# A 64-row product on one half of the TensorE array, two blocks on two halves

## The diff under test

The fifth product of a block no longer multiplies all 128 rows. It takes the 64 rows of the rounded rest alone, and the term of remainder weights x remainder is no longer computed. Block 0 of a step uses rows 0 to 63 of the array, block 1 rows 64 to 127; for that a new tile `a_twin` holds the rounded rest in both halves. The fourth products of both blocks come first, then the two fifth ones. ScalarE makes one more copy for each set of operands, and VectorE's subtraction waits for it and reads `a_twin`.

```diff
+        a_twin = [sb(f"a{n}_twin", [P, TILE], F32R) for n in (1, 2)]
...
             def rest_products(layer, j, ops):
-                rest, w = a_rest[ops], win[layer]
+                rest, twin, w = a_rest[ops], a_twin[ops], win[layer]
                 for b in range(PER_STEP):
-                    dst = ph[:, j % 2, b]
                     f = slice((PER_STEP * j + b) * P, (PER_STEP * j + b + 1) * P)
-                    nc.tensor.matmul(dst, w[:, 2, f], rest[:], start=False, stop=False)
-                    mm = nc.tensor.matmul(dst, w[:, 3, f], rest[:], start=False, stop=True)
+                    nc.tensor.matmul(ph[:, j % 2, b], w[:, 2, f], rest[:], start=False, stop=False)
+                for b in range(PER_STEP):
+                    f = slice((PER_STEP * j + b) * P, (PER_STEP * j + b + 1) * P)
+                    rows = slice(REST * b, REST * (b + 1))
+                    mm = nc.tensor.matmul(ph[:, j % 2, b], w[rows, 3, f], twin[rows, :], start=False, stop=True)
                 mm.then_inc(h_ready, 1)
...
             def round_in_rest(t):
                 sc.wait_ge(conv_step, N_CONV * (t + 1))
-                copy(a_rest[0][:], conv[:, 1], in_rounded)
+                copy(a_rest[0][0:REST, :], conv[0:REST, 1], in_rounded)
+                copy(a_twin[0][:], conv[:, 1], in_rounded)
...
                 copy(a_hi[ops][:], mid[:, 0], mid_rounded)
-                copy(a_rest[ops][:], mid[:, 1], mid_rounded)
+                copy(a_rest[ops][0:REST, :], mid[0:REST, 1], mid_rounded)
+                copy(a_twin[ops][:], mid[:, 1], mid_rounded)
...
             def low_main(ops, full, rounded, split, t):
 
-                ve.wait_ge(rounded, 2 * t + 1)
+                ve.wait_ge(rounded, 3 * t + 1)
...
             def low_rest(ops, full, rounded, split, t):
 
-                ve.wait_ge(rounded, 2 * t + 2)
-                second = a_rest[ops][REST:P, :]
-                nc.vector.tensor_tensor(second, full[REST:P, 1], second.bitcast(F32),
+                ve.wait_ge(rounded, 3 * t + 3)
+                nc.vector.tensor_tensor(a_rest[ops][REST:P, :], full[REST:P, 1], a_twin[ops][REST:P, :].bitcast(F32),
                                         ALU.subtract).then_inc(split, 1)
```

## The program it belongs to

```python
# x: (4, 4096, 192); weight: (8, 7); w_in: (192, 2048); w_out: (2048, 192), one pair for each layer
w = softmax(weight)                                   # over the 7 taps of a head
x = causal_conv(x, w)                                 # 24 channels for each of the 8 heads
x = x.reshape(16384, 192)
h = x @ moe_w_in;  x = (h - np.tanh(h)) @ moe_w_out
h = np.maximum(x @ moe2_w_in, 0.0);  out = (h * h) @ moe2_w_out
```

## Where the time went without the edit

| what | value |
|---|---|
| median of 3 runs | 2441.09 us (2440.69 to 2442.16) |
| span of the profiled execution | 2438.6 us |
| TensorE matmuls, busy | 2408.1 us (99%), 11972 instructions |
| TensorE weight loads, busy | 2054.2 us (84%) |
| VectorE, busy | 1649.7 us (68%) |
| ScalarE, busy | 1326.1 us (54%) |
| mean granted TensorE clock | 0.997 |
| the fifth products (L285) | 1024 matmuls |

### Its profile

One profiled execution on the slowest core, in us unless ns is written; L12 is line 12 of the kernel. 1 busy time (PEld: TensorE's weight loads), 2 busy tenths in 40 slices (PEclk: granted clock), 3 DMA queues, 4 the chain that ended last, 5 costly groups with the idle time before them and its releaser, 6 DMA issues.

```text
span 2438.6 us, 31544 instructions
## 1 busy us (share of the span) xinstructions
PE 2408.1 (99%) x11972; PEld 2054.2 (84%) x11972; DVE 1649.7 (68%) x1638; ACT 1326.1 (54%) x1640; POOL 68.1 (3%) x57
## 2 busy tenths in 40 slices
PE   6999999999999999999999999999999999999999
PEld 4788888888888888888888888888888888888888
DVE  8767666667666676666667666766667666666655
ACT  4555555555555555555555555555555555555554
POOL 8200000000000000000000000000000000000000
PEclk9999999999999999999999999999999999999999
DMA  4000000000000000000000000000000000000000
GB/s 126 21 13 1 13 13 13 13 13 0 13 13 13 13 0 13 13 13 13 0 13 13 13 13 13 0 13 13 13 13 0 13 13 13 13 7 11 1 7 14
DMA packets 57377, 32.75 MB, mean 13 GB/s; under 512 B 18448, under 2 KB 55312, under 8 KB 57360
## 3 DMA queue, kind: packets, MB, share of 16 engines
q1 hardware_dynamic: 57360, 32.51, 4.6%
HBM read 19.92 MB, written 12.58 MB: 13 GB/s over the span
## 4 chain that ended last, share of the span: by engine, by line
PE 97%; DVE 2%; ACT 0%; issue 0%; DMA 0%; SPq 0%; DVEq 0%; ACTq 0%
PE py L335 16%; PE ph L275 10%; PE ph L284 10%; PE ph L276 10%; PE ph L277 10%; PE ph L285 10%; PE py L337 7%; PE py L318 5%; PE py L315 5%; PE py L316 5%; PE py L317 5%; PE py L314 5%; DVE conv L647 1%; PE py L347 1%; DVE g_lo L617 1%; PE py L350 0%
## 5 line engine op out<-in xcount | busy, mean ns | idle before, releaser
L617 DVE TENSOR_TENSOR g_lo<-g,g_hi 128x1024 fp32r<-128x1024 f32 x512 | 633.5, 1237 | 368.1 <-ACT g_hi L443 239.0
L449 ACT ACTIVATE act<-ph 128x1024 f32<-128x1024 f32 x512 | 525.7, 1027 | 505.9 <-PE ph L285 505.1
L335 PE MATMUL py<-wout,g_hi 128*128 128x384 f32 x2048 | 597.8, 357 | 0.3 <-DVE g_lo L617 0.3
L337 PE MATMUL py<-wout,g_lo 128*128 128x192 f32 x2048 | 512.5, 250 | 0.0
L610 DVE SCALAR_TENSOR_TENSOR g<-ph,act 128x1024 f32<-128x1024 f32 x256 | 313.6, 1225 | 217.0 <-ACT act L449 217.0
L462 ACT ACTIVATE g_hi<-act 128x1024 fp32r<-128x1024 f32 x256 | 272.3, 1064 | 285.8 <-PE py L337 201.2
L608 DVE TENSOR_TENSOR g<-ph,act 128x1024 f32<-128x1024 f32 x256 | 313.3, 1224 | 168.3 <-ACT act L449 168.3
L275 PE MATMUL ph<-a_hi,win 128*128 128x512 f32 x1024 | 413.4, 404 | 6.1 <-DVE a_lo L623 5.4
L284 PE MATMUL ph<-a_rest,win 128*128 128x512 f32 x1024 | 409.2, 400 | 4.1 <-DVE a_rest L630 4.1
L276 PE MATMUL ph<-a_hi,win 128*128 128x512 f32 x1024 | 407.7, 398 | 0.0
L277 PE MATMUL ph<-a_lo,win 128*128 128x512 f32 x1024 | 406.4, 397 | 0.0
(11 more groups left out here) (58 smaller groups left out, 1867.3 us busy)
## 6 DMA issues: line engine op xcount, KB each, us to landing
out_y<-y_out SPq DMA_DIRECT2D x32, 384.0 KB, 3.2
x_main<-in_x SPq DMA_DIRECT2D x32, 256.0 KB, 3.0
x_rest<-in_x SPq DMA_DIRECT2D x32, 128.0 KB, 2.9
raw_out<-in_moe_w_out SPq DMA_DIRECT2D x8, 384.0 KB, 4.4
raw_in<-in_moe_w_in SPq DMA_DIRECT2D x8, 256.0 KB, 3.4
raw_in<-in_moe_w_in SPq DMA_DIRECT2D x16, 128.0 KB, 3.7
taps_raw<-in_weight SPq DMA_DIRECT2D x1, 0.2 KB
```

What stands on the lines that cost most here:

```text
L335: nc.tensor.matmul(py[:, c, 0:2 * channels], g_hi[:, j % 2, toks], wout[1][:, f, :], start=f == 0, stop=False)
L337: mm = nc.tensor.matmul(py[:, c, 0:channels], g_lo[:, j % 2, toks], wout[1][:, f, 0:channels], start=False, stop=f == blocks - 1)
L449: nc.scalar.activation(act[:, j % 2], src, ACT.Relu if layer else ACT.Tanh).then_inc(act_ready, 1)
L617: nc.vector.tensor_tensor(g_lo[:, j % 2], g[:, j % 2], g_hi[:, j % 2].bitcast(F32), ALU.subtract).then_inc(g_lo_ready, 1)
```

## Forecast, written ahead of the run

TensorE's matmul starts were taken to set the time: from 2441 us, perfectly paired halves save 119 us (2322), a later second start only 73 (2368). The forecast was the middle, 2345 us, range 2318 to 2450; copies counted nothing.

## Measured

The kernel now needs 3.4% more time.

The changed kernel takes 2525.64 us (median of 4 runs, 2521.42 to 2526.6), the kernel before 2441.41 us (4 runs): ratio 1.0341, 95% interval 1.0327 to 1.0356. It is 84 us slower, which is 84.2 / 512 = 0.164 us for each of the 512 steps (32 tiles of 16). The profiled execution has a span of 2523.2 us at a mean granted clock of 0.996 (before 2438.6 us at 0.997).

A forecast was written before the change was run, and what follows sets the result against it.

The forecast's parts named there:

- TensorE's start-to-start distances set the time: Whole kernel: TensorE holds 97% of the last chain; a step costs its matmuls start to start, 0.23 us per 512 columns.
- two half products on different rows and different banks would stream side by side: Fifth products of each step: the gain needs both halves streaming together; done perfectly, 119 us would go, ending at 2322 us.
- up to 0.09 us a step for the second one's start: Second half product: if it starts 0.09 us later, 0.143 us a step stays as gain, 73 us, ending at 2368.
- the copies and the later subtraction cost next to nothing: ScalarE's 64 added copies, 38 us, and VectorE's wait of one copy longer lie off the chain; nothing counted.
- the sum of the likeliest case: Fifth products: the middle between perfect overlap, 2322 us, and a second start 0.09 us later, 2368; forecast 2345 us.
- the strongest way to the other side: TensorE empties at every whole/half change: 0.32 us a step against 0.233 gained, 45 us lost, 2486 us; slower: chance 0.24.
- its own rival: The case of TensorE emptying at every change between whole and half array, ending at 2486 us; slower: chance 0.24.

## Afterwards

### Why the prediction was wrong

The main cause: at each change between products on all 128 rows and products on 64 rows, the next weights are not loaded under the running matmul, and each there-and-back costs 0.39 us of TensorE. The change puts one into each of 512 steps, about 200 us, and gets back 119 us, the slot of 0.233 us per step (the distance from one matmul's start to the next one's) that two half products side by side save. 512 x (0.387 - 0.233) is 79 us of the 84 measured; with the 3.4 us that the order and the copies cost it is 82. What shows it: two kernels with the same six half products and six whole ones per step took 2523.95 us with all half products in a row, and 2721.86 us with one pair of them set apart, which adds one change there and back: 197.9 us, or 0.387 us per step.

- That TensorE's start-to-start distances set the time was right: TensorE has 97% of the last chain before and after.
- That two half products on different rows and different banks would stream side by side was right, and even too careful. The forecast held back up to 0.09 us a step for the second one's start. That 0.09 us was the distance behind a product of 192 columns, which by its columns takes 0.233 x 192 / 512 = 0.087 us; it measured that product and not what a second load and issue cost. With the second half product left out altogether the kernel took 2519.31 us instead of 2525.64, 0.012 us per step, little more than the spread of the runs. The Trainium skill, TensorE: Matmul & The Clock Gate, Why this matters for your kernels, has products in distinct row groups run concurrently, starting at most 4 ns apart. The trace agrees: the two starts lie 3 to 4 ns apart, and their common row is 0.50 us long where one alone has 0.49.
- That the copies and the later subtraction cost next to nothing was right. With the order and the copies of the change, but the fifth products on all rows, the kernel took 2445.33 us beside 2441.96 (ratio 1.001, interval 1.000 to 1.002). VectorE's later subtraction is not quite off the path: TensorE's one wait for the first tile's `a_rest` is 6.2 us instead of 4.1.
- The step that failed is the sum of the likeliest case. It took off the slot that a pair saves, 512 x 0.233 = 119 us, put back part of it for the second product's start, and had no term for going into the half array and out of it. The runs showed that term as 0.387 us a step, larger than the whole gain. The forecast did name it, as the strongest way to the other side, and left it to the chance of 0.24 for slower.
- Its size there was too small as well: 2 x 0.16 = 0.32 us, the recorded length of a matmul beyond the distance of starts, which gave 2486 us. We read the trace as dividing the 0.39 us otherwise: at each change about 0.10 us before the next load starts, and about another 0.10 us of the load itself. The forecast counted an emptying and had no term for the load behind it, which is no longer hidden. And the range ended at 2450, below the time of its own rival.
- The Trainium skill, TensorEngine Tiling (Array Packing), Key Properties, states that a change of tiling mode (not of the tile alone) drains the engine. This case shows a price at the changes of shape alone: 0.387 us there and back, and none from one pair to the next. Three pairs in a row, with one change there and back, took 2523.95 us; with two whole products in the place of two of the pairs, as in the change, it is 2525.64, no more than the spread of the runs apart. So without a change a pair costs just one slot. That the engine drains at a change is not shown.

What stays open: why the load waits for those 0.10 us, whether for the array to empty or for something else in the engine. The records show when the load starts and not what held it. In the changed kernel it starts at 1200.34, while the record of the last whole product ends at 1200.41 (1199.78 + 0.63), but the ends of matmuls are modelled, so this doesn't decide it.

### What to carry to other kernels

Before half-array products are mixed into a stream of whole-array ones, count the changes of shape and not the products: here each there-and-back costs 0.39 us, and a pair of 64-row products of 512 columns gains only 0.233. By these two numbers we estimate that it takes two such pairs in a row for each change there and back to come out ahead (2 x 0.233 against 0.39), if each pair really replaces two whole products; no run here tried it. In a profile, look for a weight load that starts together with its own matmul instead of with the one before: there the load isn't hidden.

### What was not expected of the hardware

- The price of the change of shape comes in four nearly equal parts of about 0.10 us (distances of 0.33, 0.33, 0.32 and 0.34 us where a slot is 0.233). We read them as a wait and an exposed load on the way in, and the same on the way out.
- The second half product of a pair is almost free: leaving it out saves 0.012 us per step, little more than the spread of the runs, while it has its own weight load.
- Two weight loads of 64 rows, for different halves, start 3 to 4 ns apart (one row of 0.19 us for both).
